# Order of the row copies, of the first rational tiles and of the last pair's scaling in a one-core attention, MLP and expert kernel

## The chip, the cores and the metric

One core of a Trainium2 chip runs the whole kernel. The metric is the device time of one execution in microseconds (us); of the kernel before, three executions were timed, and one more was profiled. Engines are called PE or TensorE (matmul), PEld (its weight loads), DVE (VectorE), ACT (ScalarE), POOL (GpSimd) and SP (SyncE, which here issues every DMA; its queue is SPq).

## What is computed

Three stages, one after the other, all in float32:

```python
# attention: B=2, H=8, S=768, D=64; 16 centroids per head
q_assign = argmax(normalised q . normalised centroids)   # same for k
scores = where(q_assign == k_assign, q @ k.T / 8, -1e9)
x = softmax(scores) @ v                                  # -> x [1536, 512]
# rational MLP: 512 -> 2048 -> 512
h = x @ w_in
g = (a0 + a1*h + a2*h**2 + a3*h**3) / (1 + |b0|*|h| + |b1|*h**2 + 1e-6)
x = g @ w_out
# 8 experts, 512 -> 1024 -> 512, weights P from 8 rounds of row and column normalising
out = sum_e P[:, e] * (relu(x @ w1[e]) @ w2[e])
```

## The kernel before

Every matrix product is split into parts: an operand is held as a rounded high part and the rest as a low part (`PTh`/`PTl`, `winh`/`winl`, `gh`/`gl`, ...), and a product is three matmuls, high by high, high by low and low by high. In the attention the high part of a key or query row block (`KH`, `QH`) is made by ACT (`keys_hi`, `queries_hi`, lines 805 to 815), the low part (`KL`, `QL`) by POOL (`keys_lo`, `queries_lo`, lines 1322 to 1333).

**Attention.** The 16 heads of both batches are worked off as 8 pairs (`NP`). All engines run the same list of steps (`steps`, lines 255 to 268): 12 steps per pair, 6 query tiles for each head `r` of the pair; pair 0 and the last pair are written out and those between are a loop. In step `s` of a pair TensorE transposes the probabilities of the tile before, computes a part of the product with V and the scores two tiles ahead (`emit`, lines 569 to 599). The scores are one product over operands that were stacked in SBUF: `Q1`, `Q2`, `K1`, `K2` hold for head `r` the high and low rows and, in 16 more rows of `Q2` and `K2`, the one-hot cluster rows that make the mask. They are put there by DMAs of SP: `rows_copy(m, r)` (lines 365 to 373) sends six copies of 192 KB after waiting for `q_lo`, `mask_copy(m, r)` (lines 375 to 380) two of 48 KB after waiting for the mask rows that ACT wrote to `MR` (line 823). TensorE waits for all eight, `rows_in[r]`, once per head (line 541): for head 0 of the next pair in step 10 and for head 1 in step 4.

SP runs through one list per pair (`pair_loads`, lines 415 to 444): raw K and Q of the next pair, reciprocals and results of the pair before, `rows_copy` and `mask_copy` of head 1, the two `w_in` pieces of this pair (`load_win`), raw V of the next pair, and at its end:

```python
                load_win(m * 2 + 1, 1)
                if nxt:
                    rows_copy(m + 1, 0)
                pv_copy(m, 0, 0)
                if nxt:
                    mask_copy(m + 1, 0)
```

`pv_copy` (lines 382 to 388) takes the results `pvs` of half a head into `xsum` and `xlow`. POOL's part per pair: split a `w_in` piece (`win_piece`, steps 3 and 8), then `keys_lo`, `values`, `queries_lo` (steps 4 and 5), and the scaling of the pair before (`x_scale`, lines 1362 to 1372: one add, one multiplication by the reciprocals in `rb`) in step 7 and its low part (`x_lo`) in step 11. ACT makes the high part (`x_hi`, line 834) between the two. For the last pair, POOL does `x_scale` and `x_lo` right after its steps (lines 1408 and 1409), ACT does `x_hi` in step `f == 4` of the first MLP chunk (line 938).

**MLP.** The 1536 tokens are four chunks of 384 (`NCH`), the 2048 hidden columns 16 tiles (`FT`); tile number u = 16 c + f. TensorE computes `hidden(c, f)` four tiles ahead of `mlp_out(c, f)` (`mlp_chunk`, line 707); each is 12 matmuls. The first four tiles of chunk 0 are mixed with the last attention steps (`first_hidden`). Chunks 0 and 1 are batch 0, whose tokens are in pairs 0 to 3; chunks 2 and 3 are batch 1, pairs 4 to 7. TensorE waits for the last pairs' `XTh` and `XTl` in chunk 0, step f = 12 (line 712).
The rational function of a tile runs between ACT and DVE. ACT reads the hidden product three times (`mlp_reads`: `TA`, `TB`, `TC`), makes the reciprocal as Exp(-Ln) (`mlp_recip`, lines 911 to 916) and `gh` (`g_hi_part`). DVE's `mlp_step` (lines 1114 to 1157) works on three tiles at a time: the quadratic (line 1123) and the numerator (1134, 1141) of tile f, the two Newton steps (1130, 1137) and the quotient (1154) of tile f-1, and `gl` (1147) of tile f-2. In chunk 0 both also split the 16 `w_out` pieces (lines 899 and 1111), which SP loads in five parts (`load_wout`, line 451); the last part overlaps `rb` in SBUF and waits for the last scaling (line 469). At the end of a chunk ACT and DVE split the result into the `x_chunk` of the next stage (`x2_hi_part`, `x2_lo_part`), in step f = 3 of the next chunk.

**Experts.** Each expert is eight units of hidden and output products; DVE adds the weighted output tiles to `acc` (line 1273). SP stores `acc` at the end in four parts of three token tiles (768 KB) each (lines 495 to 500), each as soon as its tiles of the last expert are added.

## Time and profile before

| what | us |
|---|---|
| three timed runs: median (lowest to highest) | 1568.71 (1568.65 to 1570.68) |
| the profiled execution, its own time | 1570.01 |
| its span, first to last instruction | 1567.8 |
| PE busy in the span | 1527.0 (97%) |
| DVE, ACT, POOL busy | 1045.6, 577.8, 562.2 |
| mean granted TensorE clock | 0.997 of full |

The attention takes the first 274 us, the MLP the next 290, the experts the rest. The profile's rows give a start (us from the span's start), a duration, engine, line, operation and tiles; in brackets stands how long the engine was idle before and what ended that. Two instructions on the same engine overlap a little, so the distance between starts is the time that one costs. A busy PE is not PE at its peak.

### The profile page before, as it was taken

Reading aid. Unit: us, or ns where it says so; the run is one execution under the profiler, and the core shown is the slowest. Engines: PE = TensorE matmul, PEld = TensorE weight load, DVE = VectorE, ACT = ScalarE, POOL = GpSimd, SP = SyncE. Lnnn points to the kernel's source line nnn. Section 1 sums busy time; section 2 is a strip of 40 time slices with the busy share of each in tenths; the row PEclk is TensorE's granted clock in tenths of the full one; section 3 lists DMA queues with packets and bytes.
Section 4 is the critical chain, followed back from the end, with each engine's and each line's share of the span. In section 5 each row is a group of like instructions: output and inputs, shape, how many; then the busy total and the mean of one; then the engine's idle time right before and its main releaser. Section 6 shows DMA issues by size and latency. Waiting matters only on the chain.

```text
span 1567.8 us, 25137 instructions
## 1 busy us (share of the span) xinstructions
PE 1527.0 (97%) x8273; PEld 1418.0 (90%) x8273; DVE 1045.6 (67%) x1820; ACT 577.8 (37%) x1220; POOL 562.2 (36%) x404
## 2 busy tenths in 40 slices
PE   6999999899999999999999999999999999999998
PEld 5888888899999998899989989989898989999997
DVE  3888888899888855446556655565656556565655
ACT  4888888787777521111111111111111111111111
POOL 3464554100000222994352443432433434425320
PEclk9999999999999999999999999999999999999999
DMA  4677665200000100101110101101101101011002
GB/s 123 166 179 184 159 167 145 101 1 1 0 0 14 41 28 14 41 19 50 41 41 27 41 15 39 49 18 40 40 27 40 40 27 40 13 40 54 13 13 80
DMA packets 75138, 85.17 MB, mean 54 GB/s; under 512 B 6832, under 2 KB 53072, under 8 KB 75088
## 3 DMA queue, kind: packets, MB, share of 16 engines
q1 hardware_dynamic: 75088, 84.51, 19.4%
q8 instruction: 30, 0.49, 0.1%
q14 instruction: 20, 0.16, 0.0%
HBM read 54.65 MB, written 3.19 MB: 37 GB/s over the span
## 4 chain that ended last, share of the span: by engine, by line
PE 82%; SPq 7%; issue 4%; POOL 3%; DMA 2%; DVE 1%; ACT 0%; POOLq 0%
PE ps L762 11%; PE ps L761 11%; PE ps L763 11%; PE ps L654 9%; PE ps L653 9%; PE ps L652 9%; SPq L373 4%; PE ps L689 3%; PE ps L690 3%; PE ps L691 3%; PE ps L607 3%; PE ps L609 3%; PE ps L608 3%; DMA win_raw<-in_w_in 1%; PE ps L629 1%
## 5 line engine op out<-in xcount | busy, mean ns | idle before, releaser
L1273 DVE SCALAR_TENSOR_TENSOR acc<-ps,gate,acc 128x512 f32<-128x512 f32 x372 | 278.8, 749 | 186.7 <-PE ps L763 186.7
L761 PE MATMUL ps<-w2h,hh 128*128 128x512 f32 x768 | 299.1, 389 | 1.5 <-DVE acc L1270 1.5
L762 PE MATMUL ps<-w2l,hh 128*128 128x512 f32 x768 | 299.0, 389 | 0.0
L763 PE MATMUL ps<-w2h,hl 128*128 128x512 f32 x768 | 299.0, 389 | 0.0
L973 ACT ACTIVATE hh<-ps 128x384 fp32r<-128x384 f32 x256 | 119.4, 490 | 371.5 <-PE ps L654 210.6
L1236 DVE SCALAR_TENSOR_TENSOR hl<-ps,hh 128x384 fp32r<-128x384 f32 x256 | 141.3, 553 | 97.9 <-ACT hh L973 91.8
L1011 ACT ACTIVATE p1s<-ps 128x384 f32<-128x384 f32 x56 | 27.5, 492 | 452.9 <-PE ps L654 452.9
L763 PEld LDWEIGHTS ps<-w2h,hl 128*128 128x128 f32 x768 | 144.2, 188 | 30.1
L761 PEld LDWEIGHTS ps<-w2h,hh 128*128 128x128 f32 x768 | 144.2, 188 | 30.0 <-DVE acc L1270 1.9
L762 PEld LDWEIGHTS ps<-w2l,hh 128*128 128x128 f32 x768 | 144.2, 188 | 28.1
L1455 POOL TENSOR_SCALAR w1h<-raw 128x1792 fp32r<-128x1792 f32 x28 | 47.9, 1709 | 287.9 <-PE ps L654 287.6
L654 PE MATMUL ps<-XTh,w1l 128*128 128x384 f32 x448 | 150.7, 336 | 0.0
L653 PE MATMUL ps<-XTl,w1h 128*128 128x384 f32 x448 | 149.9, 335 | 0.0
L652 PE MATMUL ps<-XTh,w1h 128*128 128x384 f32 x448 | 149.7, 334 | 0.0
L1320 POOL TENSOR_TENSOR w1l<-raw,w1h 128x1792 fp32r<-128x1792 f32 (+2 forms) x34 | 121.6, 3580 | 2.6
L654 PE MATMUL ps<-th,w1l 128*128 128x384 f32 x336 | 113.6, 338 | 0.0
L653 PE MATMUL ps<-tl,w1h 128*128 128x384 f32 x336 | 113.3, 337 | 0.0
L1103 DVE TENSOR_TENSOR PTl<-ps,PTh 128x384 fp32r<-128x384 f32 x192 | 97.7, 549 | 23.0 <-ACT PTh L867 21.7
L652 PE MATMUL ps<-th,w1h 128*128 128x384 f32 x336 | 112.7, 335 | 0.0
L1075 DVE TENSOR_REDUCE small<-ps 128x1 f32<-128x768 f32 x96 | 91.4, 952 | 20.1 <-PE ps L547 19.8
L867 ACT ACTIVATE PTh<-ps 128x384 fp32r<-128x384 f32 x192 | 84.5, 487 | 36.1 <-PE ps L580 35.3
L1467 POOL TENSOR_SCALAR w2h<-raw 128x1024 fp32r<-128x1024 f32 x32 | 33.9, 1058 | 171.2 <-PE ps L763 138.3
(162 smaller groups left out, 3410.7 us busy)
## 6 DMA issues: line engine op xcount, KB each, us to landing
raw<-in_w SPq DMA_DIRECT2D x64, 256.0 KB, 3.2
raw<-in_w SPq DMA_DIRECT2D x32, 512.0 KB, 3.3
K<-KH SPq DMA_DIRECT2D x32, 192.0 KB, 3.5
Q<-QH SPq DMA_DIRECT2D x32, 192.0 KB, 4.0
win_raw<-in_w_in SPq DMA_DIRECT2D x16, 256.0 KB, 3.9
Kraw<-in_kT SPq DMA_DIRECT2D x8, 384.0 KB, 3.0
Qraw<-in_qT SPq DMA_DIRECT2D x8, 384.0 KB, 4.3
vraw<-in_v SPq DMA_DIRECT2D x8, 384.0 KB, 3.4
```

What stands on the lines that cost most here:

```text
L652: pe.matmul(o, ah, xh[:, k, :], start=(start and k == 0), stop=False, skip_group_check=True)
L653: pe.matmul(o, ah, xl[:, k, :], start=False, stop=False, skip_group_check=True)
L654: last = pe.matmul(o, al, xh[:, k, :], start=False, stop=(k == 1), skip_group_check=True)
L761: pe.matmul(o, lh, w2h[b][:, fh, :], start=(fh == 0), stop=False)
L762: pe.matmul(o, lh, w2l[b][:, fh, :], start=False, stop=False)
L763: last = pe.matmul(o, ll, w2h[b][:, fh, :], start=False, stop=(fh == 1))
L973: act.activation(hh[hbuf(e, s)][:, fh, thalf, :], ps[:, bank, 0:HS], ACT.Relu).then_inc(h_hi, 1)
L1075: dve.tensor_reduce(nmx(b * QT + t), ps[:, 2 * (t % 2):2 * (t % 2) + 2, 0:HS], AX.XY, ALU.max, negate=True).then_inc(max_done, 1)
L1103: dve.tensor_tensor(PTl[sl], ps[:, 4 + a, 0:HS].rearrange("p (k q) -> p k q", k=3), PTh[sl].bitcast(F32), ALU.subtract).then_inc(pt_lo, 1)
L1236: dve.scalar_tensor_tensor(out=hl[hb][:, fh, thalf, :], in0=ps[:, q, 0:HS], scalar=0.0, in1=hh[hb][:, fh, thalf, :].bitcast(F32), op0=ALU.max,
L1273: dve.scalar_tensor_tensor(out=acc[:, tt, :], in0=y, scalar=g, in1=acc[:, tt, :], op0=ALU.mult, op1=ALU.add).then_inc(y_added, 1)
L1320: return pool.tensor_tensor(dst, x, hi.bitcast(F32), ALU.subtract)
```

## The change

Six edits. (1) `rb` and `pvs` move in SBUF above the region that `w_out` uses, `GAP` bytes up; what stood behind them keeps its place but for 64 bytes. (2) `rows_copy` waits for each source just ahead of the copies that read it, and sends the four high copies first. (3) In `pair_loads` `mask_copy(m + 1, 0)` goes ahead of `pv_copy(m, 0, 0)`. (4) In chunk 0 ACT makes the reciprocal and `gh` of tile 0 ahead of its reads of tile 1, and DVE works tile 0 off ahead of tile 1 (`first_tiles`); its other steps are the same operations in the same order, put in functions. (5) The last pair's `x_scale` waits on POOL for hidden product 21 (tile 4 of chunk 1), ACT's `x_hi` of it moves to step 4 of chunk 1, TensorE's wait for it to chunk 1, step 12; TensorE's chunks are all written out instead of chunks 1 and 2 being a loop, and on ACT chunk 1 is. (6) The last load of `w_out` waits for the last reciprocals to be sent instead of for the scaling, and the last store is split into three of one tile (256 KB).

```diff
+        GAP = size(2 * FT - 4, DM)
+        (PTh, PTl, Pb, vraw, VV, OH, rcT, cB, ident, desc, small, top, mscale), o1 = pack(
...
+        assert o1 <= o_free + GAP
+        (rb, pvs, KL, Qraw, Kraw, Q1, Q2, K1, K2), o1 = pack(
+            o_free + GAP, ("rb", [P, S], F32), ("pvs", [P, 2, HS], F32),
...
-            o_free + 63488,
+            o_free + GAP + size(S) + size(2, HS),
@@ rows_copy
-                sp.wait_ge(q_lo, split)
                 src = slice(r * D, (r + 1) * D)
-                for dst, half, tile in ((K1, 1, KH), (K1, 0, KL), (K2, 0, KH), (Q1, 0, QH), (Q1, 1, QH), (Q2, 0, QL)):
-                    sp.dma_start(dst[half * D:(half + 1) * D, r, :], tile[src, :].bitcast(F32)).then_inc(rows_in[r], 16)
+                for ready, copies in ((k_hi, ((K1, 1, KH), (K2, 0, KH))), (q_hi, ((Q1, 0, QH), (Q1, 1, QH))),
+                                      (k_lo, ((K1, 0, KL),)), (q_lo, ((Q2, 0, QL),))):
+                    sp.wait_ge(ready, split)
+                    for dst, half, tile in copies:
+                        sp.dma_start(dst[half * D:(half + 1) * D, r, :], tile[src, :].bitcast(F32)).then_inc(rows_in[r], 16)
@@ pair_loads
                 if nxt:
                     rows_copy(m + 1, 0)
-                pv_copy(m, 0, 0)
                 if nxt:
                     mask_copy(m + 1, 0)
+                pv_copy(m, 0, 0)
@@ SP, behind load_wout(3)
-            sp.wait_ge(x_scaled, NP)
+            sp.wait_ge(recip_out, 16 * BH)
             load_wout(4)
@@ SP, stores
-            for s, half in ((5, 0), (5, 1), (7, 0), (7, 1)):
-                c = 2 * UNITS[s][1] + half
-                sp.wait_ge(y_added, ((E - 1) * NU + s) * YU + (half + 1) * CT)
...
+            def store(s, i, n):
+
+                tt = (2 * UNITS[s][1]) * CT + i
+                sp.wait_ge(y_added, ((E - 1) * NU + s) * YU + i + n)
+                sp.dma_start(out.rearrange("(t p) d -> p t d", p=P)[:, tt:tt + n, :],
+                             acc[:, tt:tt + n, :]).then_inc(stored, 16)
+
+            STORES = ((5, 0, CT), (5, CT, CT), (7, 0, CT), (7, CT, 1), (7, CT + 1, 1), (7, CT + 2, 1))
@@ TensorE
-                        if f + AHEAD == FT and isinstance(c, int) and c == 0:
+                        if f + AHEAD == FT and c == 1:
                             pe.wait_ge(xt_hi, BH // 2)
                             pe.wait_ge(xt_lo, BH // 2)
...
-            mlp_chunk(0, True)
-            with pe.Fori(1, NCH - 1) as c:
-                mlp_chunk(c, True)
-            mlp_chunk(NCH - 1, False)
+            for c in range(NCH):
+                mlp_chunk(c, c < NCH - 1)
@@ ACT, mlp_step
                 if first and f == 1:
-                    mlp_recip(0, 0)
+                    g_hi_part(0, 0)
                 if reads:
                     mlp_reads(c, f)
                 if first:
                     wout_piece_hi(f)
-                if first and f == 4:
+                if isinstance(c, int) and c == 1 and f == 4:
                     x_hi(NP - 1)
...
-                if f >= 2 or not first:
+                if f >= 3 or not first:
                     g_hi_part(u - 2, (f - 2) % FT)
@@ ACT, first_reads
                     mlp_reads(0, 0)
+                if t == 2:
+                    mlp_recip(0, 0)
...
-            with act.Fori(1, NCH) as c:
+            for f in range(FT):
+                mlp_step(1, f)
+            with act.Fori(2, NCH) as c:
@@ DVE
+            def first_tiles():
+
+                newton_a(0, 0)
+                newton_b(0, 0)
+                quotient(0, 0)
+                quad(1, 1)
+                numer_a(1, 1)
+                numer_b(1, 1)
+                wout_piece_lo(0)
+                g_low(0, 0)
+                quad(2, 2)
+                newton_a(1, 1)
+                numer_a(2, 2)
+                newton_b(1, 1)
+                numer_b(2, 2)
+                quotient(1, 1)
+                wout_piece_lo(1)
...
-            for f in range(1, FT):
+            first_tiles()
+            for f in range(3, FT):
                 mlp_step(0, f)
@@ POOL
             steps(emit)(pool)
+            pool.wait_ge(hid_done, FT + AHEAD + 1)
             x_scale(NP - 1)
             x_lo(NP - 1)
```

## Rows read from the trace of the kernel before

**Rows 1.** Waits of TensorE: us in total, times, longest us.

```profile
PE ps L546 <- DMA K<-MR: 7.7, 6, 1.6
PE ps L689 <- DVE gl L1147: 4.7, 1, 4.7
```

**Rows 2.** Timeline of SP's queue in one pair: start us, us, engine, line, operation.

```profile
136.62 0.40 SPq L362 DMA_DIRECT2D win_raw<-in_w_in  x1
137.95 0.48 SPq L373 DMA_DIRECT2D K<-KH  x1
...
143.14 0.71 SPq L388 DMA_DIRECT2D xsum<-pvs  x1
...
144.88 0.66 SPq L379 DMA_DIRECT2D Q<-MR  x1
...
157.12 0.42 SPq L362 DMA_DIRECT2D win_raw<-in_w_in  x1
```

**Rows 3.** Timeline of POOL, the same pair and the next.

```profile
136.09 1.83 POOL L1320 TENSOR_TENSOR QL<-QLw,QH 128x768 fp32r<-128x768 f32 x1 [0.15 <-POOL QLw L1330]
...
161.27 0.61 POOL L1357 CAST winh<-win_raw  x1 [1.00 <-DMA win_raw<-in_w_in]
...
168.00 1.83 POOL L1320 TENSOR_TENSOR QL<-QLw,QH 128x768 fp32r<-128x768 f32 x1 [0.15 <-POOL QLw L1330]
```

**Rows 4.** Timeline of TensorE, the same pair.

```profile
147.99 0.44 PE L546 MATMUL ps<-K,Q 128*128 128x384 f32 x1 [1.30 <-DMA K<-MR]
```

**Rows 5.** Waits of SP's queue over the kernel: us, times, longest.

```profile
SPq L373 <- POOL QL L1320: 13.0, 8, 7.2
```

**Rows 6.** Busy time per stretch: PE, PEld, DVE, ACT, POOL, clock, DMA share, GB/s.

```profile
138.00:139.00 1.00, 0.51 (x6) 0.29 (x3) 1.00 (x3) 1.00 (x3) 0.00 (x0) 1.00 0.61 168
```

**Rows 7.** Timeline of DVE, ACT, POOL and TensorE at the hand-over.

```profile
277.03 0.62 DVE L1123 SCALAR_TENSOR_TENSOR TB<-TA,babs,TB 128x384 f32<-128x384 f32 x1 [2.71 <-ACT TB L907]
...
279.24 0.60 ACT L914 ACTIVATE TA<-TB,babs 128x384 f32<-128x384 f32 x1
...
280.30 0.47 ACT L906 ACTIVATE TA<-ps 128x384 f32<-128x384 f32 x1
...
282.33 0.49 ACT L906 ACTIVATE TA<-ps 128x384 f32<-128x384 f32 x1
...
283.87 2.79 POOL L1369 TENSOR_TENSOR xsum<-xsum,xlow 128x768 f32<-128x768 f32 x1 [12.54 <-DMA xlow<-pvs]
...
284.88 2.21 DVE L1123 SCALAR_TENSOR_TENSOR TB<-TA,babs,TB 128x384 f32<-128x384 f32 x1
...
290.55 0.54 DVE L1147 SCALAR_TENSOR_TENSOR gl<-TC,gh 128x384 fp32r<-128x384 f32 x1
...
291.14 0.69 PE L689 MATMUL ps<-gh,wouth 128*128 128x384 f32 x1 [4.69 <-DVE gl L1147]
```

**Rows 8.** Busy time and granted clock behind that wait (columns as in rows 6).

```profile
293.00:295.00 2.00, 2.00 (x8) 2.00 (x7) 2.00 (x5) 2.00 (x5) 0.00 (x0) 0.50 0.06 20
```

**Rows 9.** Timeline, first chunk: TensorE's output product of two tiles, DVE's `gl`.

```profile
297.43 0.34 PE L689 MATMUL ps<-gh,wouth 128*128 128x384 f32 x1
...
300.25 0.55 DVE L1147 SCALAR_TENSOR_TENSOR gl<-TC,gh 128x384 fp32r<-128x384 f32 x1
...
301.61 0.34 PE L689 MATMUL ps<-gh,wouth 128*128 128x384 f32 x1
...
304.31 0.54 DVE L1147 SCALAR_TENSOR_TENSOR gl<-TC,gh 128x384 fp32r<-128x384 f32 x1
```

**Rows 10.** Timeline, second chunk, tile 17.

```profile
363.31 0.55 DVE L1147 SCALAR_TENSOR_TENSOR gl<-TC,gh 128x384 fp32r<-128x384 f32 x1
...
364.41 0.34 PE L689 MATMUL ps<-gh,wouth 128*128 128x384 f32 x1
```

**Rows 11.** DMA issues: tiles, engine, count, KB each, median us to landing.

```profile
raw<-in_w SPq DMA_DIRECT2D x64, 256.0 KB, 3.2
...
out_dram<-acc SPq DMA_DIRECT2D x4, 768.0 KB, 3.5
```

More of the change, by code:

```diff
@@ new lines, in newton_b, with numer_a, numer_b @@
+            def newton_b(u, s):
+                dve.wait_ge(newton1, u + 1)
+                dve.scalar_tensor_tensor(out=TA[:, s, :], in0=TB[:, s, :], scalar=2.0, in1=TA[:, s, :],
+                                         op0=ALU.subtract, op1=ALU.mult).then_inc(newton_r, 1)
+            def numer_a(u, s):
+                dve.wait_ge(hid_scaled, u + 1)
+                dve.tensor_tensor(TC[:, s, :], ps[:, s, 0:HS], TC[:, s, :], ALU.mult).then_inc(num_step, 1)
+            def numer_b(u, s):
+                dve.wait_ge(num_step, u + 1)
+                dve.scalar_tensor_tensor(out=TC[:, s, :], in0=TC[:, s, :], scalar=ab[:, 1:2], in1=ps[:, s, 0:HS],
+                                         op0=ALU.add, op1=ALU.mult).then_inc(hid_read, 1)
@@ new lines, in quotient, with g_low @@
+            def quotient(u, s):
+                dve.wait_ge(newton_r, u + 1)
+                dve.wait_ge(hid_read, u + 1)
+                dve.scalar_tensor_tensor(out=TC[:, s, :], in0=TC[:, s, :], scalar=ab[:, 0:1], in1=TA[:, s, :],
+                                         op0=ALU.add, op1=ALU.mult).then_inc(g_done, 1)
+            def g_low(u, s):
+                dve.wait_ge(g_hi, u + 1)
+                at_least(dve, mlp_done, u - 1)
+                dve.scalar_tensor_tensor(out=gl[:, s % 2, :], in0=TC[:, s, :], scalar=-1.0,
+                                         in1=gh[:, s % 2, :].bitcast(F32), op0=ALU.mult,
+                                         op1=ALU.subtract).then_inc(g_lo, 1)
@@ L1114, in mlp_step @@
             def mlp_step(c, f, reads=True):
                 u = c * FT + f
-                first = isinstance(c, int) and c == 0
                 s, s1, s2 = f % 4, (f - 1) % 4, (f - 2) % 4
-                one = (f >= 1 or not first) and not (isinstance(c, int) and u > NCH * FT)
-                two = f >= 2 or not first
-                h = ps[:, s, 0:HS]
+                one = not (isinstance(c, int) and u > NCH * FT)
                 if reads:
-                    dve.wait_ge(q_part, u + 1)
-                    dve.scalar_tensor_tensor(out=TB[:, s, :], in0=TA[:, s, :], scalar=babs[:, 1:2], in1=TB[:, s, :],
-                                             op0=ALU.mult, op1=ALU.add).then_inc(q_done, 1)
@@ L1125, in mlp_step @@
-                if f == 3 and not first:
+                    quad(u, s)
+                if f == 3 and not (isinstance(c, int) and c == 0):
                     x2_lo_part(c - 1)
                 if one:
-                    dve.wait_ge(recip0, u)
-                    dve.scalar_tensor_tensor(out=TB[:, s1, :], in0=TB[:, s1, :], scalar=Q_ONE, in1=TA[:, s1, :],
-                                             op0=ALU.add, op1=ALU.mult).then_inc(newton1, 1)
+                    newton_a(u - 1, s1)
                 if reads:
-                    dve.wait_ge(hid_scaled, u + 1)
-                    dve.tensor_tensor(TC[:, s, :], h, TC[:, s, :], ALU.mult).then_inc(num_step, 1)
+                    numer_a(u, s)
@@ L1156, in mlp_step @@
-                if first and f >= 1:
-                    wout_piece_lo(f - 1)
+                    numer_b(u, s)
+                g_low(u - 2, s2)
+                if one:
+                    quotient(u - 1, s1)
+                if isinstance(c, int) and c == 0:
+                    wout_piece_lo(f - 1)
+            def first_tiles():
[14 more added lines that the diff above has]
+                wout_piece_lo(1)
```

41 lines of the change are left out of this document (17 added, 24 removed).

## The prediction

> **What bounds the kernel now.** I read the list of waits first, for TensorE: which operand does it wait for, and how often. Between the start-up and the end two entries count [rows 1]: 7.7 us in six waits for the mask rows that a DMA puts under K, and one wait of 4.7 us for `gl`, the low part of the first tile after the rational function. Outside them, of the places that the change touches, only the end of the kernel is left. Everything after the first MLP chunk runs TensorE without a gap, so the change can win in three places: the pairs of the attention, the hand-over to the MLP, and the last store.
>
> In the attention the timeline of SP's queue, of POOL and of TensorE has to be laid side by side. SP starts the six operand copies of the next pair at 137.95, right after POOL's `QL` has ended (136.09 + 1.83 = 137.92), then issues two result copies (143.14) and only then the two mask copies (144.88) [rows 2, 3]. TensorE stands until 147.99 after an idle time of 1.30 [rows 4]. The same queue goes on to the `w_in` piece at 157.12; POOL takes it at 161.27 after idling 1.00 for that very DMA, and ends the next `QL` at 168.00 + 1.83 = 169.83 [rows 2, 3]. That is a closed loop without TensorE: 19.2 (SP) + 4.15 (transfer) + 8.56 (POOL) = 31.9 us, and 168.00 - 136.09 = 31.91 is the period of the pair. TensorE and what feeds it would do with 31.91 - 1.30 = 30.6. **So taking the mask copy forward is not enough to remove the waits for good: it moves TensorE once, the loop then catches it again.** What shortens each pair is whatever shortens the loop.
>
> In the hand-over [rows 7] the two engines to compare are DVE and POOL. POOL's add for the last pair's scaling starts at 283.87, and the DVE operation that starts at 284.88 lasts 2.21 instead of the 0.62 that the same line takes at 277.03. Two more have this pattern (2.16 and 2.20). TensorE has nothing to do from 291.14 - 4.69 = 286.45 on. The clock is what it costs beyond the wait: from 293 to 295 it is granted at half (0.50, the level of 1.2 GHz) and 8 matmuls start in 2 us [rows 8].
>
> **The change, part by part.** Times are on the clock of the old trace.
>
> *Copies of the next pair.* They no longer wait for `QL` ahead of the first, so SP goes on from the `w_in` piece (136.62 + 0.40) and starts near 137.1 instead of 137.95, 0.8 earlier; k_hi and q_hi are ready by then. `KL` and `QL` are asked for at the fifth and sixth copy, when both are long there. SP's own waits say what this can give in all: 13.0 us in eight waits for `QL`, 7.2 of it in the prologue, where the first mask rows come later anyway; 5.8 for the seven pairs [rows 5]. Against it stands the transfer itself: in the microsecond after the wait the 16 DMA engines are still busy for 0.61 [rows 6], so only 0.39 per pair, 2.7 in all, is time in which nothing moved. If the copies are bound by the transfer, nothing beyond it comes, and perhaps nothing at all. I take 3.8, near the middle of 2.7 and 5.8, because the burst is long enough to fill the engines only after its first copies.
>
> *Mask copies ahead of the result copies.* The two result copies between 143.14 and 144.88 go behind, so the masks are issued 1.74 earlier; landing gains all of it if the issue sets it, about half (0.9) if a backlog of transfers does. I take 1.3. SP now waits for the mask rows before it may send a result part; ACT has written them some microseconds before SP gets there, and the next user of `pvs` comes six steps later, so that wait costs nothing; if the cover went, SP's queue (the next raw loads, the next pair's copies) would stand behind it. This 1.3 counts once, not per pair, since it is a shift between TensorE and the loop.
>
> Together the last mask copy lands 5.1 earlier. TensorE cannot win more than the 7.7 it waits. **Attention: -5.1, between -0.9 and -7.7.**
>
> *Hand-over.* ACT's Ln and Exp of tile 0 may start when DVE's `TB` is written (277.03 + 0.62 = 277.65) instead of at 279.24; the pair takes 1.2, so the reciprocal is there at 278.9. DVE does its two Newton steps and the quotient one behind the other, three operations that wait for each other, at 0.6 each: 280.7. ACT's copy to `gh` follows (0.5), and its reads of tile 1 start at 281.1 instead of 280.30, 0.8 later. DVE takes tile 1's three operations from 282.05 to 283.85, the first `w_out` low part, and `gl` of tile 0 is ready at 284.95, before TensorE asks for it at 286.45. The wait of 4.69 and the low clock behind it are gone.
> The cost comes one tile later. ACT's three reads and a `w_out` part take 2.03 (280.30 to 282.33), so it reads tile 2 from 283.1 to 285.1 with that part, and the reciprocal of tile 1 is there at 286.3. From then DVE has twelve operations up to `gl` of tile 1. DVE's steady step has eight operations in 4.06 (300.25 to 304.31), 0.51 each [rows 9], so the twelfth ends at 292.4. TensorE is ready for it one step of 4.18 (297.43 to 301.61) after 286.45, at 290.6: it waits 1.8. That is little more than the longest wait in the attention (1.6, no fall of the clock there), so I count no clock. The third output product then starts at 292.4 + 4.18 = 296.6, where it started at 301.61, and DVE keeps ahead by 0.12 per step. **Hand-over: -5.0**; -3 if the clock falls again (the eight matmuls that [rows 8] shows in 2 us would be 11 or 12; some 4 us run so).
>
> *Last pair's scaling in the second chunk.* What collided in the first chunk collides now where tile 20's hidden product is done, at 364.41 - 4.18 = 360.2 [rows 10]. The reserve there is small: `gl` of tile 17 ends at 363.31 + 0.55 = 363.86, and TensorE takes it at 364.41. POOL's add falls first on four `x2` subtractions that read PSUM, and overlaps one DVE operation by 0.7; its multiplication holds up the next Newton step by 1.8 minus what was over: `gl` comes 1.8 later, TensorE waits 1.3. ACT stands in front of the scaling result for about 1.3 and copies it; POOL's `XTl` subtraction then blocks a quotient for 1.6, which costs 0.5 more at tile 18. **+1.8**, between 0 (the operations slip past each other) and +4.8 (three collisions of 1.6, all on the path, as in the old place). DVE wins back 0.6 per step afterwards (seven operations of 0.51 against 4.18), so nothing follows.
> The Trainium skill (SBUF — State Buffer, "Who interferes with whom") says that of a DVE instruction with two SBUF inputs and a GpSimd instruction that reads SBUF the second to issue is blocked until the first is done, and that a DVE instruction with one SBUF input is not touched. By that rule the sum is the +1.8 above; were every DVE operation slowed, it would be about +3.2. The long DVE operation ends 0.43 after POOL's add (283.87 + 2.79), which speaks for the rule.
>
> *`w_out`'s last load* waits for the last reciprocals to have been sent, not for the scaling; it is used late in the chunk: 0. *TensorE's and ACT's unrolled chunks*: the first and last chunk were written out before and ran at the same step as the loop: 0. *The new SBUF order* moves buffers and no work: 0.
>
> *Last store.* 768 KB leave after the last addition and take 3.5; now the last store has one tile of 256 KB. Loads of 256 KB take 3.2, but in short pieces [rows 11]. The end moves by 0.3 (that row) to 2.3 (if the time went with the bytes). I take **-1.2**, half-way.
> The Trainium skill (DMA: Bandwidth & Descriptors, "Anatomy of one DMA") fits 2.0 us plus the bytes at 436 GB/s, on another queue; by it the store would shrink from 3.8 to 2.6, an estimate of 1.2; the measured 3.5 is close to it.
>
> **Sum**: -5.1 - 5.0 + 1.8 - 1.2 = **-9.5** against the profiled execution's own 1570.0 (span 1567.8 and 2.2 around it): 1560.5. That execution is 1.3 above the median of the runs shown, 1568.7, so the prediction for the median is **1559.2**.
>
> **Rivals.**
> 1. *The copies are bound by the transfer.* The loop keeps its period and the attention gives only the one-time 1.3. For it: 0.61 of the hole after the wait is filled already [rows 6]. Against: the other 0.39. -1.3 - 5.0 + 1.8 - 1.2 = -5.7: 1563.0.
> 2. *The loop falls behind TensorE altogether.* All 7.7 go: -12.1: 1556.6. For it: 5.8 + 1.74 is nearly 7.7. Against: 5.8 counts SP's wait, not bytes.
> 3. *The collision in the second chunk hits in full* (+4.8) and the first tiles' wait drops the clock (-3): -5.1 - 3 + 4.8 - 1.2 = -4.5: 1564.2.
> 4. *Slower.* The wait in the second chunk holds the ACT queue too (scaling result, then tile 20's reciprocal), DVE and ACT starve each other and TensorE stands with the clock at half. One such round costs what the old hand-over did, 4.7 + about 2 = 6.7. It decides only from 1.8 + 9.5 + 3.1 = 14.4 on, more than two full rounds; three (20.1) would give +8.8: 1577.5. Against: tile 18 follows with DVE already free.
> 5. *A copy or a wait is not what it seems*, the rows arrive as before and the masks too: only the hand-over and the store remain, -4.4: 1564.3.
>
> **How the numbers follow.** A measurement of this kernel can tell about 0.2%, 3.1 us, from no change: faster is below 1565.6. Forecast 0.46, rival 1 0.18, rival 2 0.18, rival 3 0.10, rival 4 0.02, rival 5 0.06. The ends of the unknown costs widen each by 1 to 2 us. 1555.5 to 1565.0 leaves out most of rival 4, and the tails of 2, 3 and 5. Faster: all but rival 4 and a third of rivals 3 and 5: 0.92; within 0.2% 0.06; slower 0.02.
>
> **What the new profile would show.** SP's first copy of a pair follows the `w_in` piece at once, and the mask copies directly follow the operands. TensorE's wait for the masks is 2 to 3 us in all, in the later pairs, and the pair's period 31.4 (rival 2: no such wait, period 30.6; rival 1: period still 31.7). Tile 0's output product starts without a wait, tile 1's after 1.8. In the second chunk one or two waits for `gl`, 1.8 together, beside DVE operations of over 2 us. From the last addition to the end 1.2 less. The forecast is wrong if the mask waits keep their length, if the clock falls after tile 1, or if a wait of over 4 us stands in the second chunk.

## The result, and the profile after

| | before | after |
|---|---|---|
| median of 12 runs each, side by side | 1570.18 us | 1565.63 us |
| lowest to highest | 1568.65 to 1572.33 | 1562.88 to 1566.89 |
| profiled execution (span) | 1570.01 (1567.8) | 1562.96 (1560.8) |
| TensorE waits for the mask rows | 7.7 in 6 | 0.2 in 1 |
| TensorE waits for `gl` | 4.7 in 1 | 3.8 in 3 |
| TensorE waits for `PTl` | 8.1 in 16 | 9.5 in 19 |

The ratio is 0.9966, 95% interval 0.9957 to 0.9975: 5.3 us faster (3.9 to 6.7), or 4.6 by the two medians, where 9.5 were forecast; 1565.6 lies above the range, also because the kernel before took 1.5 more beside it than in the runs shown ahead. The profiled execution gained 7.05, but it lies at the lower end: four runs of the changed kernel took 1562.9 to 1563.3, eight 1564.4 to 1566.9.

Waits of TensorE after (us in total, times, longest), against [rows 1]; the last line is the kernel before's wait for `PTl`:

```profile
PE ps L590 <- DVE PTl L1115: 9.5, 19, 1.3
...
PE ps L699 <- DVE gl L1166: 3.8, 3, 1.7
...
PE ps L556 <- DMA K<-MR: 0.2, 1, 0.2
```

```profile
PE ps L580 <- DVE PTl L1103: 8.1, 16, 1.3
```

The mask wait is nearly gone. The attention ended only 3.24 earlier all the same. The mark for it are the transposes that wait 1.3 for `PTl` near its end, in the kernel before and in the changed one:

```profile
270.44 0.92 PE L580 MATMUL ps<-ident,Pb 128*128 128x128 f32 x6 [1.31 <-DVE PTl L1103]
```

```profile
267.20 0.92 PE L590 MATMUL ps<-ident,Pb 128*128 128x128 f32 x6 [1.33 <-DVE PTl L1115]
```

From this mark to the end of the span are 1297.4 in the kernel before and 1293.6 in the changed one, 3.8 less, and this part hardly varies: 1293.4 in `again`, 1293.5 in `guard` (both below). What the medians gained beyond 3.8 is 0.8, or 1.5 by the ratio. That is an estimate of what the attention gave in the middle execution; 3.2 is what it gave in the profiled one.

Timeline of SP's queue, one pair:

```profile
167.10 0.40 SPq L365 DMA_DIRECT2D win_raw<-in_w_in  x1
167.77 1.12 SPq L378 DMA_DIRECT2D K<-KH  x2
168.94 1.56 SPq L378 DMA_DIRECT2D Q<-QH  x2
170.55 0.87 SPq L378 DMA_DIRECT2D K<-KL  x1
171.46 0.97 SPq L378 DMA_DIRECT2D Q<-QL  x1
172.54 0.82 SPq L384 DMA_DIRECT2D Q<-MR  x1
173.41 1.09 SPq L384 DMA_DIRECT2D K<-MR  x1
174.72 0.55 SPq L393 DMA_DIRECT2D xsum<-pvs  x1
```

TensorE in the same pair and the one before it:

```profile
132.65 1.01 PE L590 MATMUL ps<-ident,Pb 128*128 128x128 f32 x6 [0.27 <-DVE PTl L1115]
138.06 1.01 PE L590 MATMUL ps<-ident,Pb 128*128 128x128 f32 x6 [0.49 <-DVE PTl L1115]
...
163.73 1.01 PE L590 MATMUL ps<-ident,Pb 128*128 128x128 f32 x6 [0.38 <-DVE PTl L1115]
169.18 1.01 PE L590 MATMUL ps<-ident,Pb 128*128 128x128 f32 x6 [0.47 <-DVE PTl L1115]
177.44 0.44 PE L556 MATMUL ps<-K,Q 128*128 128x384 f32 x1 [0.24 <-DMA K<-MR]
```

The copies follow the `w_in` piece at once and the masks follow the operands: `Q<-MR` goes out 5.4 after the `w_in` piece, 8.3 in [rows 2]. But TensorE, which waits for the masks in both, goes on 177.44 - 167.10 = 10.34 after that piece, against 147.99 - 136.62 = 11.37 in [rows 2, 4]: of 2.8 us of earlier issue 1.03 arrives. The 16 DMA engines are busy all the while. Busy time per stretch of the kernel before (last columns: clock, DMA share, GB/s):

```profile
139.00:146.00 7.00, 7.00 (x50) 6.75 (x49) 6.31 (x11) 6.00 (x14) 4.67 (x4) 1.00 1.01 225
```

The hand-over and the second chunk, TensorE:

```profile
289.11 0.44 PE L699 MATMUL ps<-gh,wouth 128*128 128x384 f32 x1 [1.72 <-DVE gl L1166]
...
293.37 0.34 PE L699 MATMUL ps<-gh,wouth 128*128 128x384 f32 x1
...
357.70 0.44 PE L699 MATMUL ps<-gh,wouth 128*128 128x384 f32 x1 [1.46 <-DVE gl L1166]
...
362.74 0.45 PE L699 MATMUL ps<-gh,wouth 128*128 128x384 f32 x1 [0.61 <-DVE gl L1166]
```

Tile 0 has no wait, tile 1 one of 1.72, and the third output product starts 301.61 - 293.37 = 8.24 earlier: 3.24 from the attention, 5.0 from the hand-over [rows 7, 9]. In this stretch the clock stays whole:

```profile
287.00:289.00 2.00, 0.38 (x3) 0.06 (x1) 2.00 (x6) 1.97 (x5) 0.00 (x0) 1.00 1.01 391
289.00:291.00 2.00, 1.89 (x11) 1.89 (x12) 2.00 (x5) 1.73 (x5) 0.00 (x0) 1.00 0.11 36
```

The second chunk gives back 1.46 + 0.61 = 2.07, the two waits above. DVE and POOL there:

```profile
352.26 1.85 POOL L1423 TENSOR_TENSOR xsum<-xsum,xlow 128x768 f32<-128x768 f32 x1 [84.18 <-PE ps L619]
...
352.81 1.72 DVE L1135 SCALAR_TENSOR_TENSOR TB<-TB,TA 128x384 f32<-128x384 f32 x1
...
354.29 1.95 POOL L1426 TENSOR_TENSOR xsum<-xsum,rb 128x768 f32<-128x768 f32 x1 [0.18 <-POOL xsum L1423]
...
354.92 1.74 DVE L1141 SCALAR_TENSOR_TENSOR TA<-TB,TA 128x384 f32<-128x384 f32 x1
...
357.29 2.05 POOL L1374 TENSOR_TENSOR XTl<-xsum,XTh 128x768 fp32r<-128x768 f32 x1 [1.05 <-ACT XTh L846]
...
357.57 2.19 DVE L1159 SCALAR_TENSOR_TENSOR TC<-TC,ab,TA 128x384 f32<-128x384 f32 x1
```

From the last addition (1557.53 + 0.75) to the end of the span are 2.5, in the kernel before 4.0 (1563.81 to 1567.8). DMA issues (KB each, median us to landing), against [rows 11]:

```profile
out_dram<-acc SPq DMA_DIRECT2D x3, 768.0 KB, 3.6
out_dram<-acc SPq DMA_DIRECT2D x3, 256.0 KB, 2.1
```

So -3.2 - 5.0 + 2.1 - 1.5 = -7.6 in this execution, of which 0.6 went again in small pieces elsewhere. Three of the four terms are near the forecast; the attention is not, and by the constant rest of 1293.4 to 1293.6 it is what differs from execution to execution.

### The profile page after: what moved, and what is told of

It is laid out like the page before. It is cut to its first block, busy times and chain, and to the rows that moved or that the text cites. A ratio compares the mean times of both kernels' runs of the same rounds, so it can differ in the third digit from the quotient of the medians.

```text
span 1560.8 us, 25030 instructions
## 1 busy us (share of the span) xinstructions
PE 1527.7 (98%) x8273; PEld 1416.4 (91%) x8273; DVE 1044.2 (67%) x1820; ACT 579.1 (37%) x1220; POOL 562.4 (36%) x404
## 4 chain that ended last, share of the span: by engine, by line
PE 89%; DVE 4%; issue 3%; ACT 3%; ACTq 0%; POOL 0%; DMA 0%; DVEq 0%; POOLq 0%
PE ps L769 11%; PE ps L771 11%; PE ps L770 11%; PE ps L664 9%; PE ps L663 9%; PE ps L662 9%; PE ps L590 3%; PE ps L699 3%; PE ps L700 3%; PE ps L701 3%; PE ps L617 3%; PE ps L574 3%; PE ps L619 2%; PE ps L618 2%; PE ps L531 2%
## 5 line engine op out<-in xcount | busy, mean ns | idle before, releaser
L769 PEld LDWEIGHTS ps<-w2h,hh 128*128 128x128 f32 x768 | 144.2, 188 | 29.9 <-DVE acc L1324 1.9
L590 PE MATMUL ps<-ident,Pb 128*128 128x128 f32 x576 | 87.3, 284 | 9.6 <-DVE PTl L1115 9.5
```

The lines of the kernel that those rows point to most:

```text
L590: last = pe.transpose(ps[:, 4 + a, k * P:(k + 1) * P], Pb[:, t1 % 2, a, k * P:(k + 1) * P], ident[:])
L769: pe.matmul(o, lh, w2h[b][:, fh, :], start=(fh == 0), stop=False)
```

## The experiments

18 runs, of 16 further kernels: `again` is the changed kernel once more and `late_again` is `late` once more. A ratio is to the kernel before on the same chip, with its 95% interval; a time in us beside it is worked out from the ratio. An edit shown with - and + is shortened.

**The edits to SP's queue, one by one.** `rows` is the kernel before with both (per-copy waits, masks ahead of the result copies), `waits_only` has the first, `mask_only` the second; `again` is the changed kernel once more.

```
-  sp.wait_ge(q_lo, split)          # ahead of all six copies
+  wait for k_hi, q_hi, k_lo, q_lo, each ahead of its own copies   (waits_only, rows)
-  pv_copy(m, 0, 0); mask_copy(m + 1, 0)
+  mask_copy(m + 1, 0); pv_copy(m, 0, 0)                           (mask_only, rows)
```

> The changed kernel once more, nothing altered, to see a second profiled execution. The twelve timed executions lie in two groups: four near 1563.1 and eight from 1564.4 to 1566.9, and the profiled one (1562.96) is of the fast group, 7.05 below the profiled one of before, while the medians differ by 4.55. Theory A (the MLP stages vary: how POOL and DVE meet in the second chunk): a slower execution shows more than the 2.1 us of waits for gl in the second chunk. Theory B (the attention varies, with the DMAs' landing): a slower execution reaches the first output product later than 284.9 us and the MLP looks as before. Theory C (the clock falls at the 1.7 us wait for tile 1): the granted clock is 0.5 behind it and the matmuls of some 3 us take twice as long.

0.9965 (0.9952 to 0.9979); profiled 1563.64, mask waits 2.8 in 6. The same gain; how it is split over waits differs. The attention's mark lies 0.8 later (268.03), the waits for `gl` are 3.8 again, and behind the mark all is as in the first profile: of the three theories only B (the attention varies) fits. But this profile, too, is of an execution below the median.

> The kernel before with the two edits of the copies alone (waits just ahead of the copies that read, masks ahead of the results). Theory 1 (the waits for the masks are only partly won, because they covered ACT's copy XTh of the pair before, which delays PTh at the same step): all mask waits go, the pair's period falls from 31.7 to 31.1, the attention ends about 3.2 earlier, time about -3 us. Theory 2 (the prediction's: 5.1 from the attention, lost again elsewhere in the changed kernel): -5. Theory 3 (the timed executions do not follow the profiled one): nearer to -1.

0.9981 (0.9972 to 0.9990), 3.0 us (1.6 to 4.4), as theory 1 had it: that is what the attention's edits bring. No mask wait is left.

> The kernel before with the waits of the operand copies just ahead of the copies that read, and the old order of masks and results. SP starts each pair's copies 0.8 earlier, which shortens the loop of SP and POOL: the pair goes from 31.7 to 31.1 to 31.5, the mask waits stay in part. If the copies are bound by the transfer, the loop keeps its 31.7 and the attention ends less than 1 earlier.

> The kernel before with the mask copies ahead of the result copies and nothing else. By the closed loop of SP and POOL (31.7 us, TensorE not in it) this shifts TensorE once by up to 1.3 and the waits for the masks come back in later pairs, shortened only by what the pair needs: the attention ends 1 to 1.5 earlier and KL stays behind OH. If instead the masks alone were the bound, all six waits go at once, and the attention ends 3 or more earlier.

`waits_only` 0.9998 (0.9989 to 1.0007), `mask_only` 0.9993 (0.9985 to 1.0002): neither alone can be told from no change. `mask_only` still waits 7.8 in 5 for the masks, as the loop of SP and POOL would have it; its attention ended 1.9 later in the profile, not the expected 1 to 1.5 earlier. `waits_only` has nearly no mask wait (0.28) and gains nothing, so something took its place. It is seen in all six pairs of `waits_only` and of `late` (below), in five of `rows`, and in one of the changed kernel. DVE and POOL in `late`:

```profile
131.14 1.83 POOL L1374 TENSOR_TENSOR KL<-Kraw,KH 128x768 fp32r<-128x768 f32 x1
...
131.51 1.89 DVE L1081 TENSOR_TENSOR OH<-OH,top 128x384 f32<-128x384 f32 x1
```

and TensorE behind them:

```profile
133.45 0.54 PE L544 MATMUL ps<-ident,OH 128*112 128x128 f32 x3 [0.38 <-DVE OH L1081]
134.78 1.01 PE L590 MATMUL ps<-ident,Pb 128*128 128x128 f32 x6 [0.80 <-DVE PTl L1115]
```

POOL's subtraction for `KL` and DVE's one-hot product `OH` meet in every pair. Where POOL starts first, DVE's takes 1.9 instead of 0.57, and TensorE waits 0.38 + 0.80. In the kernel before DVE was ahead of `KL` in all six pairs (130.93 against 131.39), and POOL had idled for the `w_in` load. In `tail_only` (below), which has the same attention, POOL was ahead in two of six:

```profile
131.54 1.84 POOL L1325 TENSOR_TENSOR KL<-Kraw,KH 128x768 fp32r<-128x768 f32 x1
131.91 1.89 DVE L1074 TENSOR_TENSOR OH<-OH,top 128x384 f32<-128x384 f32 x1
```

And being ahead of `KL` did not leave `OH` alone: it met POOL's operation before, `winl`. In the kernel before:

```profile
130.15 1.28 POOL L1320 TENSOR_TENSOR winl<-win_raw,winh  x1 [0.18 <-POOL winh L1357]
130.93 0.92 DVE L1069 TENSOR_TENSOR OH<-OH,top 128x384 f32<-128x384 f32 x1
```

`OH` ends at 131.85, 0.42 after `winl`; in the six pairs it is 0.41 or 0.42, and `OH` takes 0.63 to 1.16. So far this is a correlation; the tests of it are further down.

**The last pair's scaling, moved.** `early` is the changed kernel with the scaling back in the first chunk, `late` has it later in the second.

```
-  if c == 1 and f == 4: x_hi(NP - 1)            # ACT
+  if c == 1 and f == 9: x_hi(NP - 1)                            (late)
-  pool.wait_ge(hid_done, FT + AHEAD + 1)        # POOL
+  pool.wait_ge(hid_done, FT + AHEAD + 5)                        (late)
```

> The changed kernel with the last pair's scaling put back to its old place (POOL right after its steps, ACT's XTh in step 4 of the first chunk, tile 0 still worked off first). If the lock between POOL and DVE made the old wait, two or three DVE operations of 2.2 us are back at the hand-over, TensorE waits 4 to 5 us for gl of tile 1 instead of 1.7, the clock may fall, and the 2.1 us in the second chunk are gone: 1 to 4 us slower than the changed kernel. If the order of the first tiles was what helped and the lock costs nothing, it is 2 us faster than the changed kernel.

0.9973 (0.9962 to 0.9984). DVE's 2.21 and 2.20 return, now ahead of tile 1's `gl`, and so does the low clock:

```profile
291.43 0.46 PE L699 MATMUL ps<-gh,wouth 128*128 128x384 f32 x1 [4.16 <-DVE gl L1166]
```

```profile
291.00:293.00 2.00, 1.57 (x6) 1.57 (x7) 2.00 (x2) 1.09 (x3) 1.76 (x1) 0.68 0.00 0
```

> The changed kernel with the last pair's scaling four tiles later in the second chunk (POOL from hidden product 25 on, ACT's XTh in step 9), where gl is ready 3 us before TensorE asks for it instead of 0.55. If the 2.1 us of waits come from the small reserve at the chunk's edge, both waits go and the time is 2.1 us below the changed kernel. If the collision costs the same anywhere (three times 1.6 us), waits of about 1 to 2 us stand there too.

0.9947 (0.9933 to 0.9961), median 1563.3, and again:

> The same kernel as late, again, as the base for the three runs beside it: 0.9947 of before (0.9935 to 0.9960), period of the pair 31.1 to 31.5.

0.9947 (0.9935 to 0.9960). One wait for `gl` is left, the 1.7 at tile 1. Three DVE operations beside the scaling take 2.06 to 2.20 here too, but TensorE waits for none: where DVE has a reserve, the collisions cost nothing. The 2.1 of the second chunk were a matter of place.

**The order of the tiles.** The changed kernel with DVE's and ACT's old order in the first chunk.

```
-  first_tiles(); for f in range(3, FT): mlp_step(0, f)
+  for f in range(1, FT): mlp_step(0, f)         # old mlp_step, DVE and ACT
```

> The changed kernel with the two tiles in their old order (DVE takes the second tile's three operations ahead of the first tile's Newton steps, ACT likewise), everything else as changed, the scaling in the second chunk too. In the kernel before, three DVE operations of the first chunk took 2.2 us instead of 0.6 beside POOL's scaling, 4.9 together, and the wait for gl was 4.69. If the scaling alone made that wait, it is gone here without the new order: no wait for gl at the first tile or one below 0.5, none of 1.7 at the second, the clock stays at 1.00, and the median is that of the changed kernel (0.996 to 0.998 of before) or up to 1.7 below it. Rival, that the new order is needed: a wait of 1.5 to 3 us for gl at the first tile, the clock possibly at half behind it, and a ratio 0.1 to 0.3% above the changed kernel's.

0.9957 (0.9944 to 0.9970): as good as the changed kernel. The theory (no wait, or one below 0.5) missed, and so did the rival's slower time; its wait of 1.5 to 3 is there, at tile 0, with the clock at 1.00:

```profile
286.14 0.44 PE L699 MATMUL ps<-gh,wouth 128*128 128x384 f32 x1 [1.55 <-DVE gl L1201]
```

The expectation counted three long DVE operations, but only two (2.21 at 284.88, 2.16 at 287.00) lay ahead of `gl` of tile 0; at 0.6 each they are 3.2 shorter, and 4.69 - 3.2 = 1.5 stay. The new order turns these 1.55 at tile 0 into 1.72 at tile 1. From the attention's mark to the third output product are 31.2 in the kernel before, 26.2 in the changed one and 26.0 here. **Moving the scaling brought the whole gain of the hand-over; putting tile 0 first brought nothing on top of it.** With the scaling in its old place the order is worth a little: 30.2 in `early`, 30.7 to 31.5 in six profiles with the old order.

**The last store alone**, on the kernel before.

```
-  out: chunk by chunk, the last with CT = 3 tiles
+  STORES = ((5, 0, CT), (5, CT, CT), (7, 0, CT), (7, CT, 1), (7, CT + 1, 1), (7, CT + 2, 1))
```

> The kernel before with the last store alone changed: the last three tiles are stored one by one, so that 256 KB instead of 768 KB leave after the last addition. The prediction gave 1.2 for it, and in the changed kernel the time from the last addition to the end is 1.5 shorter. Theory: the median is 1.5 below before's, ratio 0.9990 (0.9985 to 0.9995), and the last addition comes at the same time as before. Rival: the extra waits and issues on SP, or the three small stores, take part of it back: ratio 0.9995 to 1.0005.

0.9987 (0.9978 to 0.9995), 2.0 us (0.8 to 3.5). The last addition ends at 1563.79, in the kernel before at 1563.81, and the span 2.5 later instead of 4.0: -1.5.

**Holding POOL back.** If the collision is the cause, POOL's `KL` should wait until DVE's product is done.

```
   def keys_lo(m):
       pool.wait_ge(k_hi, m + 1)
+      pool.wait_ge(onehot_done, m + 1)          # from pair 1 on
```

> The changed kernel with one more wait: POOL may start KL of the next pair only when DVE's one-hot product OH is written. Theory L (lock): with the masks early, the loop of SP and POOL runs ahead until KL, two SBUF inputs, starts a few tenths of a us before DVE's OH, which then takes 1.9 instead of 0.6 to 1.4 and holds up the maximum and PTl behind it; the pair takes 31.5 instead of 31.1, in most timed executions, and this makes the slow group. With the wait DVE's OH is never 1.9, the pair takes 31.1 or less in every execution, the attention ends near 267 and the timed median falls to about 1563, with no group at 1566. Theory D (the slow group comes from the DMAs' landing, the long OH only goes with it): still two groups and a median near 1565.5.

> Both: the scaling of the last pair four tiles later and KL behind OH. Theory L: the two gains add, 2.1 below the run with the wait alone, median near 1561, 0.6% below the kernel before. Theory D: near 1563.3, as with the later scaling alone.

`guard` (on the changed kernel) 0.9970 (0.9960 to 0.9979), `late_guard` (on `late`) 0.9957 (0.9944 to 0.9970): no gain. The profile of `guard` shows why this does not settle it:

```profile
164.88 1.29 POOL L1374 TENSOR_TENSOR winl<-win_raw,winh  x1 [0.18 <-POOL winh L1413]
...
166.74 1.81 POOL L1374 TENSOR_TENSOR KL<-Kraw,KH 128x768 fp32r<-128x768 f32 x1 [0.57 <-DVE OH L1081]
```

```profile
165.07 1.52 DVE L1081 TENSOR_TENSOR OH<-OH,top 128x384 f32<-128x384 f32 x1
```

`OH` now meets `winl`, the operation ahead of `KL`, and ends 0.42 after it (1.4 to 1.6 long in three of six pairs), and POOL idles 0.57 more in the loop of SP and POOL. In `late_guard` `OH` is short in five of six pairs (0.56 to 0.95), the pairs take 31.1 to 31.4 instead of 31.5, and mask waits are back (2.3 in 5): with the one cause held off, the loop most likely holds the pair.

**ACT's copy of the scaled result** (0.83, ahead of two `PTh` copies in step 10) put behind them; on `late`, and with the wait above.

```
-  if s == 10 and current and pair > 0: x_hi(pair - 1)     # ahead of the PTh copies of step 10
+  if s == 10 and current and pair > 0: x_hi(pair - 1)     # behind them
```

> The changed kernel with the scaling late in the second chunk, and in each pair ACT's copy of the scaled result moved from ahead of its two PTh copies of step 10 to behind them. In the changed kernel TensorE waits 0.3 to 0.6 for a PTl part in that step, behind the copy of 0.83. If that copy takes back part of the mask wait, those waits go: 0.3 to 0.6 per pair in seven pairs, 2 to 4 us, median 1559 to 1561, where the version without this edit had 1563.3. If instead the period is held at 31.5 by the subtraction on POOL and the one-hot product on DVE that stand in each other's way (POOL first, DVE's operation 1.9 us), nothing is won: the waits for OH stay at about 1.0 per pair and the median is 1563 to 1564.

> As the run before it, and POOL's subtraction for KL waits until DVE's one-hot product is done, so that POOL can't be first. If the lock of the two was what kept the gain of the moved copy away, this version has a period below 31.2, and a median 1 to 3 us below the 1564.5 that the same version without the moved copy had. If the copy didn't matter, 1564 to 1565, with waits for PTl as before (9.4 us in 17).

`xhi_behind` 0.9939 (0.9926 to 0.9952), `late_guard_xhi` 0.9950 (0.9937 to 0.9963): not to be told from 0.9947 and 0.9957; the 1559 to 1561 of the expectation were not reached (median 1562.8). In the profile of the first, its slowest execution (1566.6), TensorE stood once, in the last pair, longer than in any other profile for the masks:

```profile
243.95 0.68 PE L556 MATMUL ps<-K,Q 128*128 128x384 f32 x1 [4.07 <-DMA K<-MR]
```

```profile
235.00:241.00 6.00, 4.89 (x33) 4.48 (x31) 5.08 (x9) 5.04 (x13) 4.23 (x3) 1.00 1.05 201
```

The DMA engines were busy, but moved less: in the 7 us that begin 1.05 behind the first copy 199 GB/s, where the kernel before has 225 and the changed kernel 219. Why is open.

**The collision, taken out by order.** Instead of waiting, POOL does its two operations for `V` first: the 0.5 copy and the subtraction of 1.2 stand where the 1.8 stood. `win_early` shortens the loop instead, `both_moved` does both. All on `late`.

```
   if s == 4: values(pair * 2 + 1, 1, pair)      # was behind keys_lo
   if nxt and s == 4: keys_lo(pair + 1)                          (values_first, both_moved)

   if nxt: load_win(m * 2, 0)                    # was behind mask_copy(m, 1)
   rows_copy(m, 1); mask_copy(m, 1)                              (win_early, both_moved)
```

> late, with POOL's two operations on the V tile (0.8 and 1.0 us) ahead of the KL subtraction (1.84) in step 4 instead of behind it. Theory, the collision: DVE's one-hot product now meets an operation of 1.0 instead of 1.84 or one with a single input, takes at most 1.2 instead of 1.9, TensorE's waits of about 1.0 per pair for OH go, and the period falls from 31.5 to 31.1 or less: median 1.5 to 3 below late's. KL is needed by SP only as the fifth copy, 6 us later. Rival, the loop: POOL's queue is as long as before and QL comes at the same time, so the period stays within 0.1 of late's and the median within 1 us.

> late, with the first w_in load of a pair sent ahead of the second head's operand copies instead of behind its masks, so 6 us earlier. In the runs where DVE comes first, POOL idles 1.0 to 1.4 us for that load ahead of its KL. Theory, the loop: POOL runs 1.0 to 1.4 earlier per pair, SP's copies too, the mask waits for the first head vanish in every pair and the loop is off the path; but the 256 KB delay the second head's operands by about 1.1 (256 KB at the burst's 230 GB/s), which may show as a wait of up to 1 in step 6 or 7. By the collision theory POOL then always comes first (period 31.5, OH waits 7 us in 7), and the median is late's within 1 us; by the loop theory alone the period is below 31.1 and the median 2 to 3 below late's.

> Both edits. If the collision and the loop each held the period in turn, only this one falls clearly: period 30.6 to 30.9, no mask waits, no OH waits but the first, median 1558.5 to 1560.5 (3 to 5 below late's). If something else holds it (the chain PTh, PTl of ACT and DVE, whose waits are 0.3 to 0.8 in most pairs), the period stays at 31.0 to 31.2 and the median is 1 to 2 below late's.

`values_first` 0.9903 (0.9887 to 0.9918), median 1556.2 where `late` beside it (`late_again`) had 1563.3: more than twice the 1.5 to 3 expected. `win_early` 0.9947 (0.9934 to 0.9960): no gain; POOL comes first in all six pairs, and `OH` takes 1.9 each time, as the collision theory said. With the load sent early POOL no longer idles for it, which fits the reading that the idling had held `KL` behind `OH`. `both_moved` 0.9902 (0.9886 to 0.9918): nothing over the swap alone. DVE, POOL and TensorE in `values_first`:

```profile
128.85 0.58 DVE L1081 TENSOR_TENSOR OH<-OH,top 128x384 f32<-128x384 f32 x1
...
129.11 1.19 POOL L1374 TENSOR_TENSOR VV<-vraw,VV 128x384 fp32r<-128x384 f32 x1
...
130.27 1.81 POOL L1374 TENSOR_TENSOR KL<-Kraw,KH 128x768 fp32r<-128x768 f32 x1
...
131.03 1.01 PE L590 MATMUL ps<-ident,Pb 128*128 128x128 f32 x6 [0.26 <-DVE PTl L1115]
...
145.17 1.01 PE L590 MATMUL ps<-ident,Pb 128*128 128x128 f32 x6 [0.59 <-DVE PTl L1115]
...
161.36 1.01 PE L590 MATMUL ps<-ident,Pb 128*128 128x128 f32 x6 [0.27 <-DVE PTl L1115]
```

`OH` is back at 0.58, in each pair: `winl` has ended at 128.55, before it starts, the copy beside it reads one tensor, and POOL's subtraction for `V` comes after it. The period is 161.36 - 131.03 = 30.33, where `late` had 31.5. Six pairs by 1.2 are 7.1: the whole difference of the medians. `late` waits 0.38 + 0.80 at this place, this version 0.26, and by the starts of the matmuls on both sides the place costs 1.1 less. There is no mask wait. (The profile of `late_again` shows the other side: DVE first in all six pairs, `OH` at 0.6 to 1.7, mask waits of 3.8 in four, and an attention that ends only 0.9 earlier than in `late`. Either side costs about the same.) The four runs lie within 1.1 us, those of the changed kernel within 4.0; but the five of `win_early`, with the collision in every pair, also lie within 1.1.

**What the swap does by itself, and what is left after it.** `before_values` is the swap on the kernel before; `values_xhi` is `values_first` with ACT's copy behind the two `PTh` copies.

> The kernel before with POOL's two V operations of step 4 ahead of its KL subtraction, nothing else. There DVE's one-hot product already came first in all six pairs, but it took 0.9 to 1.4 instead of 0.6, and KL 2.1 instead of 1.8. Theory, the loop of SP and POOL holds the kernel before: POOL's queue gets shorter by at most 0.3 per pair (KL no longer blocked), so mask waits stay (5 to 8 us) and the median is 0 to 2 below before's, ratio 0.9987 to 1.0000. Rival, the collision was everything: mask waits go here too, period 30.4, ratio 0.995 to 0.996 (6 to 8 us).

0.9977 (0.9967 to 0.9986): 3.6 us, more than the theory's 2 and half of the rival's 6 to 8. Mask waits of 6.0 in seven remain. The swap is worth twice as much once SP no longer holds the pair (7.1 on `late`).

> The version with late scaling and V ahead of KL, and ACT's copy of the scaled result behind its two PTh copies in step 10. In the version without it one wait of 0.59 to 0.61 for PTl stands behind that copy in each of six pairs, 3.6 us in all. If that is the last thing that holds the period: period 30.33 - 0.6 = 29.7 and median 1556.2 - 3.6 = 1552.6. If a wait takes its place (masks, since the loop then has to keep up with 29.7, or POOL's XTl subtraction, which starts up to 1 us later and can meet DVE operations with two SBUF inputs), half or less of it: 1554 to 1556.5.

0.9886 (0.9871 to 0.9901), median 1553.65, the fastest version: 17.4 below the median of the kernel before. The 0.6 waits are gone, the period is 29.9; 2.6 of the 3.6 arrived.

## Why the prediction was wrong

**The failed step is "Attention: -5.1".** It measured -3.2 in the profiled execution and about -0.8 to -1.5 by the medians (an estimate, see the result). The loop of SP and POOL was read rightly in the main: the masks' wait fell from 7.7 to 0.2 (2.8 in `again`), and the edit that moves the masks does little alone. But the pair shown was the longest of the trace: the five distances between `QL` starts there are 31.33 to 31.91, 31.62 in the mean, and 31.30 in the changed kernel. Three things in the step were wrong.
- *"two entries count"*, in the reading of the waits. A third, longer in total than either, was left out: TensorE waited for `PTl` 8.1 in 16. One of these waits stands right behind `OH` in every pair (0.27 to 0.65). They rose to 9.5 in 19 while the masks' wait went.
- *"TensorE and what feeds it would do with 30.6."* This took the wait for the masks off the period and put nothing on. `waits_only` has almost no mask wait and no gain: what feeds TensorE in time when TensorE is held up is late when it isn't. Freed from its wait for `w_in`, POOL starts `KL` ahead of DVE's `OH`, and the pair stops at 31.5; or it starts behind, `OH` meets `winl`, and the pair takes about 31.1 with waits for `PTl` of 0.3 to 0.8. `values_first` takes both meetings away and reaches 30.33, near the 30.6 of the prediction; `values_xhi` with 29.9 shows that this was no floor either. The swap was tried on `late` and on the kernel before, not on the changed kernel itself. The prediction weighed that collision in the MLP and did not look for it in the attention, where the same two engines run side by side and the kernel before already had `OH` at 0.6 to 1.2, where it takes 0.57 alone.
- *"I take 3.8" and "I take 1.3"* for earlier copies and masks: with the DMA engines busy throughout 139 to 146, 1.03 came of 2.8. The half-filled microsecond of [rows 6] was the exception in the burst, not its rule. This is rival 1's argument. Its price for the attention, 1.3, is too low for the profiled execution (3.2) and for `rows` (3.0), and near what the medians leave for it.

**Hand-over, -5.0: measured -5.0**, with the wait of 1.8 at tile 1 (1.72) and the clock at 1.00 as forecast. Its credit was given to the wrong edit: the new order brought nothing once the scaling was away. And the clock was partly luck. A wait of 1.78 for the masks in `guard`, which ends at 117.79, has the low level behind it:

```profile
118.00:120.00 2.00, 2.00 (x10) 1.90 (x10) 0.89 (x1) 0.25 (x1) 2.00 (x2) 0.56 0.92 290
```

**Second chunk, +1.8: measured +2.1.** The collisions are where they were put, on the Newton steps and on a quotient; `late`, where TensorE waits for none of them, shows that they need not cost anything. The Trainium skill (SBUF — State Buffer, "Who interferes with whom") has the second to issue blocked until the first is done. The traces agree: 131.51 + 1.89 is 0.43 after the end of POOL's `KL`, and in the second chunk DVE's product that reads PSUM took its 0.55 at 354.45, in the midst of POOL's 354.29 + 1.95. That page also says that issue order decides who is blocked. The traces agree: with `OH` ahead, `KL` takes 2.15 instead of 1.83. But the order by itself decided little here (the attentions of `late` and `late_again` end 0.9 apart); keeping the two from meeting is worth 1.2 us per pair.

**Last store, -1.2: measured -1.5.** A store of 256 KB landed in 2.1, one of 768 KB in 3.5 to 3.6.

**Rivals.** 1 has the sum nearest to the result (-5.7, measured -5.3), but partly by luck: it kept the loop's period, which fell by 0.3. 2 (all 7.7 go) had the right wait and the wrong consequence: it vanished and the time did not. 3 came true in neither half. 4 did not occur. 5 gives -4.4, close to the 4.6 of the medians, but its mechanism did not occur: the masks came earlier, and `rows` gains 3.0 without the other edits.

The forecast gave 0.92 to faster, and the interval (0.9957 to 0.9975) bears that out, though the median stands just above the 1565.6 that it named for it, worked out from 1568.7. The range was too narrow because each case priced how much of the wait would vanish, and none what would be late in its place.

## What to carry to other kernels

Before a wait is credited, ask what else becomes due at the same moment; the floor of a period is not the period minus its longest wait. When DVE and POOL run side by side, list their operations with two SBUF inputs and see which of them overlap: changing POOL's order (not adding a wait, which here only picked another partner) brought 7.1 on `late`, more than the 5.3 of the whole change, and 3.6 on the kernel before. And when an edit has two parts at one place, undo each: the one that took the more code, the order of the tiles, was worth nothing beside the other.

## What the runs showed of the hardware

- A DVE operation with two SBUF inputs that met a POOL subtraction under way ended 0.40 to 0.43 after it: `OH` behind `winl` in six of six pairs of the kernel before, `OH` behind `KL` in six of six of `late`.
- Which of the two engines comes first at one place is settled by tenths of a microsecond. POOL's `KL` was first in six of six pairs in `late`, `waits_only` and `win_early`, in five in `rows`, in two in `tail_only`, in one in the changed kernel, in none in `again`, `late_again` and the kernel before. `late` and `late_again` are one kernel: the order can differ from execution to execution. The spread of the runs does not follow from it alone: 4.0 in the changed kernel, 1.1 both without the collision (`values_first`) and with it in every pair (`win_early`). What makes it is open.
- The operand copies keep all 16 DMA engines busy at 199 to 234 GB/s, where weight loads reached 391. In such a burst the first issues of SP take 0.4 to 0.6 and the later ones 0.8 to 1.1; that a full queue is the cause is likely, not tested.
- TensorE's clock after a wait of about 2 us goes either way. It stayed at 1.00 behind 1.72 (the changed kernel), 1.76 (`late_again`), 1.88 (`mask_only`) and 2.16 (`late_guard_xhi`), and fell to 0.50 behind 1.78 (`guard`), 1.86 and 2.59 (`mask_only`) and 2.33 (`before_values`), as behind those of 4.07 to 4.69.
- A mask wait of 4.07 appeared in one execution at 199 to 201 GB/s. What slowed the transfers wasn't found, nor why `mask_only`'s waits reached 2.6.
